# The four Gram steps of a unit as one run of 24 products

## What was changed

The four Gram steps stand side by side in the step order, ahead of T4, Z4 and P5 of the other unit. On TensorE their 24 products are issued at GA0, after a wait for all four banks. Each bank's semaphore count is raised as before. GA1 to GA3 issue nothing on TensorE. In the slot of T4 ScalarE makes the high part of GA3 before it copies T4.

```diff
-STEP_ORDER = [(FIRST_AHEAD, "KT"), (SECOND_AHEAD, "P4"), (FIRST_AHEAD, "GA0"), (FIRST_AHEAD, "GA1"), (SECOND_AHEAD, "T4"),
-              (SECOND_AHEAD, "Z4"), (SECOND_AHEAD, "P5"), (FIRST_AHEAD, "GA2"), (FIRST_AHEAD, "GA3"), (SECOND_AHEAD, "T5"),
+STEP_ORDER = [(FIRST_AHEAD, "KT"), (SECOND_AHEAD, "P4"), (FIRST_AHEAD, "GA0"), (FIRST_AHEAD, "GA1"), (FIRST_AHEAD, "GA2"),
+              (FIRST_AHEAD, "GA3"), (SECOND_AHEAD, "T4"), (SECOND_AHEAD, "Z4"), (SECOND_AHEAD, "P5"), (SECOND_AHEAD, "T5"),
...
             def inv(step, u):
-                copies(step, u)
                 n = imm(u, step) - 1
+                if step != "T4":
+                    copies(step, u)
                 if n > 0:
                     high_of(Unit(IMM_STEP[n][0]), IMM_STEP[n][1])
+                if step == "T4":
+                    copies(step, u)
...
-                    i = int(step[2])
-                    if i % 2:
+                    if step != "GA0":
                         return
-                    n = imm(u, f"GA{i + 1}") - len(X)
-                    if n > 0:
-                        out.append((Unit(IMM_STEP[n][0]), IMM_STEP[n][1]))
+                    banks = [xbank(u, f"GA{i}") for i in range(4)]
+                    for n in range(imm(u, "GA1") - len(X), imm(u, "GA3") - len(X) + 1):
+                        if n > 0:
+                            out.append((Unit(IMM_STEP[n][0]), IMM_STEP[n][1]))
                     wait_inv_out(pe, (u, "KT"), *out)
-                    if i == 0:
-                        pe.wait_ge(s_qhi, u.count(1, 1))
-                        pe.wait_ge(s_qlo, u.count(1, 1))
-                    banks = (dst, xbank(u, f"GA{i + 1}"))
-                    for m in range(2):
-                        pair = i + m
+                    pe.wait_ge(s_qhi, u.count(1, 1))
+                    pe.wait_ge(s_qlo, u.count(1, 1))
+                    for pair in range(PAIRS):
+                        m = pair % 2
                         for n, (w, x) in enumerate(((kq_hi, kq_hi), (kq_hi, kq_lo), (kq_lo, kq_hi))):
                             for j in range(2):
                                 rows = slice(j * DP, (j + 1) * DP)
-                                mm = nc.tensor.matmul(banks[j][:, 2 * P * m:2 * P * (m + 1)], w[rows, u.tri, pair, 0, :],
+                                mm = nc.tensor.matmul(banks[pair // 2 * 2 + j][:, 2 * P * m:2 * P * (m + 1)], w[rows, u.tri, pair, 0, :],
```

## The computation

```
k_n = k / (norm(k) + 1e-6);  state = 0
for t in range(S):                       # S = 768, head_dim = 48
    y[t]  = q[t] @ state
    v_old = state^T k_n[t]
    state = state + beta[t] * outer(k_n[t], v[t] - v_old)
x = y as (3072, 384), heads side by side
xn = x / sqrt(mean(x*x) + 1e-6) * rms_g
x  = (silu(xn @ w_gate) * (xn @ w_val)) @ w_out          # d_ff 1536
h  = x @ w2_in;  out = (h * tanh(softplus(h))) @ w2_out  # d_ff 2048
```

## Where the time went without the edit

| | |
|---|---|
| time, median of 3 runs | 1120.27 us (1118.66 to 1121.44) |
| profiled execution | 1118.61 us, span 1116.8 us |
| TensorE (PE) busy | 1068.1 us, 96% |
| ScalarE (ACT) busy | 644.8 us, 58% |
| VectorE (DVE) busy | 536.7 us, 48% (165.5 of the 260 us from 400 to 660) |
| GpSimd (POOL) busy | 449.7 us, 40% |
| granted TensorE clock, mean | 0.985 of full speed |
| share of TensorE in the chain that ended last | 91% |

### Profiler output for the unedited kernel

One profiled execution on the slowest core, in us unless ns is written; L12 is line 12 of the kernel. 1 busy time (PEld: TensorE's weight loads), 2 busy tenths in 40 slices (PEclk: granted clock), 3 DMA queues, 4 the chain that ended last, 5 costly groups with the idle time before them and its releaser, 6 DMA issues.

```text
span 1116.8 us, 36418 instructions
## 1 busy us (share of the span) xinstructions
PE 1068.1 (96%) x15964; PEld 829.4 (74%) x15964; DVE 536.7 (48%) x1021; ACT 644.8 (58%) x1244; POOL 449.7 (40%) x315
## 2 busy tenths in 40 slices
PE   3667999999999999999999999999999999999998
PEld 1347999999999999999999999974444444444443
DVE  6666666666666666666666653453121222212211
ACT  6897777777777777777777765464332323333322
POOL 5666666666666666666666661000000000000000
PEclk8789999999999999999999999999999999999999
DMA  4330111111111111111111000340000001010000
GB/s 140 108 114 24 32 31 32 32 32 31 32 31 31 32 31 32 31 32 32 31 31 32 17 17 10 119 161 29 29 29 29 29 4 54 1 57 1 22 8 29
DMA packets 40364, 44.47 MB, mean 40 GB/s; under 512 B 6032, under 2 KB 34320, under 8 KB 39824
## 3 DMA queue, kind: packets, MB, share of 16 engines
q1 hardware_dynamic: 40208, 42.15, 12.7%
HBM read 32.70 MB, written 9.44 MB: 38 GB/s over the span
## 4 chain that ended last, share of the span: by engine, by line
PE 91%; DVE 3%; ACT 3%; POOL 1%; issue 1%; DMA 0%; SPq 0%; DVEq 0%; ACTq 0%
PE bank L1281 26%; PE bank L1319 17%; PE bank L1334 16%; PE bank L1292 13%; PE bank L1163 3%; PE bank L1189 3%; PE bank L1205 3%; PE bank L1203 2%; PE bank L1245 1%; PE bank L1241 1%; PE bank L1222 1%; PE bank L1252 1%; POOL Noff L658 1%; PE bank L1143 1%; DVE bank L986 1%
## 5 line engine op out<-in xcount | busy, mean ns | idle before, releaser
L658 POOL TENSOR_TENSOR Noff<-NA_hi,const 128x512 f16<-128x512 f16 (+1 forms) x144 | 257.6, 1804 | 120.9 <-ACT NA_hi L714 115.2
L883 ACT ACTIVATE g_hi<-bank 128x512 f16<-128x512 f32 x96 | 57.3, 597 | 234.9 <-PE bank L1319 234.9
L1094 DVE TENSOR_TENSOR g_lo<-gg,g_hi 128x512 f16<-128x512 f32 x96 | 66.4, 692 | 258.6 <-ACT gg L886 258.5
L1281 PE MATMUL bank<-xT_hi,wg_hi 128*128 128x128 f16 x864 | 157.8, 219 | 2.9 <-DVE wo_lo L1048 2.9
L1281 PE MATMUL bank<-xT_hi,wv_hi 128*128 128x128 f16 x864 | 156.5, 220 | 2.2 <-DVE hid_lo L1040 2.2
L1281 PE MATMUL bank<-xT_lo,wg_hi 128*128 128x128 f16 x864 | 157.7, 219 | 0.0
L1281 PE MATMUL bank<-xT_hi,wg_lo 128*128 128x128 f16 x864 | 157.6, 219 | 0.0
L1292 PE MATMUL bank<-hid_hi,wo_hi 128*128 128x128 f16 x864 | 156.4, 220 | 0.2 <-DVE hid_lo L1040 0.2
L1281 PE MATMUL bank<-xT_lo,wv_hi 128*128 128x128 f16 x864 | 156.4, 219 | 0.0
L1281 PE MATMUL bank<-xT_hi,wv_lo 128*128 128x128 f16 x864 | 156.3, 219 | 0.0
L1292 PE MATMUL bank<-hid_lo,wo_hi 128*128 128x128 f16 x864 | 156.2, 219 | 0.0
(11 more groups left out here) (157 smaller groups left out, 2925.2 us busy)
## 6 DMA issues: line engine op xcount, KB each, us to landing
stage<-w_out SPq DMA_DIRECT2D x7, 768.0 KB, 4.9
k_raw<-k_tok SPq DMA_DIRECT2D x24, 192.0 KB, 2.4
q_raw<-q_col SPq DMA_DIRECT2D x48, 96.0 KB, 3.0
v_raw<-v_tok SPq DMA_DIRECT2D x24, 192.0 KB, 2.9
x_col<-x2T SPq DMA_DIRECT2D x24, 192.0 KB, 2.1
xt<-x_col SPq DMA_DIRECT2D x6, 768.0 KB, 4.3
out_col<-ot SPq DMA_DIRECT2D x5, 768.0 KB, 3.5
stage<-w_in SPq DMA_DIRECT2D x3, 1024.0 KB, 4.8
```

What stands on the lines that cost most here:

```text
L658: nc.gpsimd.tensor_tensor(Noff[:, u.par, level % 2, hs, :], NA_hi[:, u.tri, hs, 0, :], mask, ALU.mult).then_inc(s_pm, 1)
L883: nc.scalar.activation(g_hi[:, x.f % 4, :], HB[x.f % 4][:, :], ACT.Mish, scale=1.0 / W_SCALE).then_inc(s_ghi, 1)
L1094: nc.vector.tensor_tensor(g_lo[:, x.f % 4, :], gg[:, x.f % 2, :], g_hi[:, x.f % 4, :], ALU.subtract).then_inc(s_glo, 1)
L1281: mm = nc.tensor.matmul(out[:, m * P:(m + 1) * P], w[:, k, f * P:(f + 1) * P], x[:, u.par, k, :], start=(k == 0 and i == 0), stop=(k == KT ...
```

## Measured

The kernel now needs 6.1% more time.

The changed kernel took 1189.56 us against 1120.66 before: ratio 1.0612, 95% interval 1.0596 to 1.0628, so 6.1% slower.

What follows compares the result with a forecast made beforehand. TensorE was taken to bound the steady units; T5's 1.7 us and the Gram run's 0.3 us make 2.0 us a unit, 42 us over 21 units, with saved switches absorbed: 1161 us, range 1138 to 1172.

Steps and rivals of the forecast that it cites:

- TensorE bounds the steady units: In the steady units TensorE finds work almost without a hole; VectorE, about 60% busy, only has to deliver in time.
- The saved switch, 0.25 us a unit, is absorbed: One switch per unit into and out of 64-row products goes, some 6 us over 24 units, absorbed in T5's wait.
- The run waits for the eviction of P4, 0.3 us: The Gram run needs all four banks, including the one P4 filled, so its products start 0.3 us later.
- T5 waits behind P5, 1.7 us a unit: T5, now right behind P5, waits for VectorE to evict P5 and comes about 1.7 us late.
- The terms of the sum: VectorE's time from first masking to Pm of P5 ready: 4.76 + 1.6 + 1.3 + 1.0 + 0.65 + 0.68 = about 9.9 us.
- kn (the normalised keys) with its small operations, about 1.0 us: On VectorE, kn with its small operations comes ahead of P5's eviction and adds about 1.0 us.
- The start-up stays as it is: The start-up, like the second MLP, stays as it is; no time was added for it.
- 2.0 us of the forecast: Delay per unit: T5 about 1.7 us late plus 0.3 us at the start of the Gram products.

## Review

### Why the prediction was wrong in size

The forecast was 1161 us, 1172 at most. The kernel became 6.1% slower, 1120.7 to 1189.6 us. The direction and the mechanism were forecast rightly; two terms of the sum were too small, the delay of T5 and the start-up. The main cause is the step order, not the single run of 24 products. With the four Gram steps side by side, VectorE, which works in its own order, has all four maskings and all four low parts of the Gram banks to do before it evicts P5, and T5, which reads that eviction, stands directly behind P5 on TensorE. VectorE's work from the first masking to the eviction of P5 grew from 4.76 to 9.80 us without idle time, and TensorE, which had no wait in the steady part, now stands still for it. The distance from unit to unit grew from 27.77 to 30.62 us; T5 alone starts 1.47 us late from start to start of TensorE's products, P5 accounts for 0.86. With the operations for the normalised keys moved behind that eviction and nothing else changed, the kernel took 1155.7 us and T5 no longer waited. By the code the bank rotation sets a second limit: T4, Z4, P5 and T5 take the banks of GA0 to GA3 and have to wait for those low parts too. No run tests that one by itself.

Point by point:

- **TensorE bounds the steady units.** Right: before the change no wait of TensorE is seen from 390 to 470 us.
- **The saved switch, 0.25 us a unit, is absorbed.** Right, the size slightly high. Before the change, a run began 0.15 us behind the start of an MLP product, where MLP products follow each other at 0.056, and the next product followed the last of a run at 0.20 where the pairs inside follow at 0.11: about 0.19 us for one switch in and out. With two runs in the new order this second switch was there again, the delay of TR (the step of the state chain whose right side VectorE makes) was 0.20 us shorter, and the kernel was not slower but 0.38 us a unit faster. The Trainium skill ("TensorEngine Tiling (Array Packing)", Key Properties) says that a change of the tiling mode drains TensorE; the gap agrees, though no run here isolates a drain as its cause.
- **The run waits for the eviction of P4, 0.3 us.** Right: 0.38. With two runs it went, and the kernel took 1177.9 us.
- **T5 waits behind P5, 1.7 us a unit.** Mechanism right, size too small: 2.47. The terms of the sum add up to 9.99 us, not 9.9, so the delay they give is 1.84. VectorE's eviction of P5 ended 10.47 us behind the first masking, 0.48 later than that, and T5 started another 0.15 us behind it, for which the sum had no term. Part of the delay appears earlier in the unit, since TR and P5 wait for the same VectorE work. With ScalarE copying T4 first P5 started 0.47 us earlier and T5's wait grew from 1.31 to 1.80 us, with the time unchanged at 1190.3 us.
- **kn (the normalised keys) with its small operations, about 1.0 us.** This term failed: from start to start they took 1.03 us before and 1.68 after (450.19 to 451.87). kn alone took 1.32 us in place of 0.56, because it now starts 0.24 us after GpSimd has begun to build Noff, a masked copy of the Gram values, and GpSimd is busy until 451.53. With kn moved a little earlier, where GpSimd was idle, it took 0.56 again in all units. The longer kn is worth 0.65 us a unit, over 19 distances about 12 us; this is an estimate, for no run shortened kn and left it in its place. (With kn earlier the time fell only to 1183.6 us, because TR then waited for VectorE.) The Trainium skill ("SBUF — State Buffer", section "SBUF: two separate sides") says that a VectorE instruction with two SBUF inputs and a GpSimd instruction that reads SBUF need the same port pair, which the one who starts first holds for the whole instruction. The trace agrees in the main: kn ends 0.41 us after GpSimd's operation, and the next operation of GpSimd took 2.44 us instead of 2.13. But 0.41 is less than the 0.56 that kn takes alone: it ended sooner than if all of it had run behind GpSimd's operation.
- **The start-up stays as it is.** This step failed, for it was put at nothing: VectorE's operation Z, which comes once a unit, is 15.8 us later in the third unit, as much as the whole miss of the 19 steady distances. Of this 3.2 us are there at the first Z, 6.8 come up to the second and 5.8 up to the third. The same order of steps holds there: from 60 to 135 us T steps waited 7.4 us for VectorE's evictions of P steps and for low parts, and before the change for neither in that window. Moving kn later or splitting the run brought the third Z forward by 5.6 and 4.9 us. The granted clock was lower too, 0.77, 0.76 and 0.84 in the three stretches of 20 us from 60 us on, where it was 0.88, 0.94 and 1.00. How the rest divides between the waits and the clock is open.

The sum of what was measured: 2.0 us of the forecast over the 19 steady distances is 38, the rest of the distance (0.84 each) 16, the start 15.8, the end 1.4: 71.2 of span. The forecast was 42 for 21 units, so 29 were missed.

The cause was tested from both sides. Two runs in the new order left 58 us of the loss. Moving kn behind the eviction of P5, with TensorE's stream untouched, took the loss from 69 to 36 us and T5's wait to nothing. One masking instruction a bank in place of two on top (this kernel leaves out the beta of four of the eight heads) made VectorE's stretch from the first masking to the end of the fourth 0.39 us shorter, and the unit shorter by the same 0.39. With kn moved and two runs the kernel took 1145.2 us, and P5 was left waiting for ScalarE's copy of T4, which stands behind the high part of GA3, which waits for the last masking. From start to start of TensorE's products P5 accounts for 0.86 of the remaining 1.0 us a unit and TR for 0.14. P5's wait comes of VectorE's backlog and of ScalarE's swapped order together: in the slot of T4 the change put the high part first. Moving kn and copying T4 first in one kernel was not run, so how much of the 0.86 us the swap costs once T5 is free is open.

### What to carry to other kernels

When steps are brought together on the bounding engine, add up what their evictions ask of the engine behind it between the first of them and the next result that the bounding engine reads. An engine that is busy for half of the time can still be late for 10 us on end. A step that reads an eviction needs a distance, and the distance is counted in that engine's queue, not in steps. And a fast way to tell such a cause is to move unrelated small work in that queue and see whether the unit follows. A wait taken away ahead of such a reader is not a saving, since it comes back at the reader.

### What the hardware showed beyond that

- kn (two SBUF inputs) on VectorE stretched from 0.56 to 1.32 us when it began 0.24 us into a GpSimd operation that reads SBUF. The tiny 128x8 TENSOR_SCALAR did the same, 0.59 us in place of 0.16, beginning at 443.35, with kn moved earlier, while GpSimd was busy until 443.92. Low parts, maskings and evictions read a PSUM bank and kept their 0.68 and 0.88 us beside GpSimd. (One row of each: a low part from 451.87, a masking from 445.58 and the eviction of P5 from 453.07, with GpSimd busy from 445.28 to 448.31 and from 450.38 to 456.01.) GpSimd's row with the first of the two operations in the changed kernel:

```profile
450.38 1.15 POOL L658 TENSOR_TENSOR Noff<-NA_hi,const 128x512 f16<-128x512 f16 x1 [2.07 <-ACT NA_hi L717]
```

- One masking over 512 columns took 0.75 us, two over 256 took 0.88 together. From start to start it was 0.66 against 0.79: the join saved 0.13 us.
- TensorE's products of 64 rows ran in pairs, one pair in 0.109 us from start to start, in runs of 12 and of 24 alike.
